# The second product of a time-mix stage as seven block products over pairs of units

**Trace summary.** The page is one execution under the profiler, slowest core; times in us unless marked ns, Lnnn a source line. Parts: engine busy times, 40 slices in busy tenths (PEclk is TensorE's granted clock), DMA queues, the critical chain, the costliest instruction groups (busy, mean ns, idle before and its releaser), DMA issues.

```text
span 723.5 us, 12712 instructions
## 1 busy us (share of the span) xinstructions
PE 718.9 (99%) x4230; PEld 676.7 (94%) x4230; DVE 473.0 (65%) x1245; ACT 325.4 (45%) x899; POOL 200.3 (28%) x354
## 2 busy tenths in 40 slices
PE   9999999999999999999999999999999999999998
PEld 7999999999999999999999999998888888888898
DVE  7988888875988875888884412347474655647361
ACT  6876544433544442544443331337353543527160
POOL 4876564333343332334432440210000000000000
PEclk9999999999999999999999999999999999999999
DMA  9965535542435544343531323012120111120201
GB/s 204 234 149 92 85 58 113 77 70 68 54 45 84 103 81 72 56 57 57 112 63 25 97 88 121 34 44 77 23 61 19 30 54 34 45 44 1 44 0 44
DMA packets 240751, 50.99 MB, mean 70 GB/s; under 512 B 221936, under 2 KB 237872, under 8 KB 240688
## 3 DMA queue, kind: packets, MB, share of 16 engines
q1 hardware_dynamic: 236368, 44.86, 32.9%
q0 software_dynamic: 1280, 4.72, 1.8%
q10 hardware_dynamic: 3040, 0.61, 0.5%
HBM read 37.17 MB, written 12.98 MB: 69 GB/s over the span
## 4 chain that ended last, share of the span: by engine, by line
PE 98%; DVE 1%; issue 0%; ACT 0%; POOL 0%; DVEq 0%; POOLq 0%
PE bank L889 21%; PE bank L905 21%; PE bank L971 14%; PE bank L993 11%; PE bank L801 5%; PE bank L980 4%; PE bank L769 4%; PE bank L877 4%; PE bank L842 3%; PE bank L1015 2%; PE bank L806 2%; PE bank L799 2%; PE bank L764 1%; PE bank L726 1%; PE bank L858 1%; PE bank L1002 1%
## 5 line engine op out<-in xcount | busy, mean ns | idle before, releaser
L1135 ACT ACTIVATE hid_hi<-bank 128x384 fp32r<-128x384 f32 x96 | 47.2, 492 | 117.5 <-PE bank L889 117.4
L1424 DVE SCALAR_TENSOR_TENSOR hid_lo<-bank,hid_hi 128x384 fp32r<-128x384 f32 x96 | 53.3, 555 | 68.2 <-ACT hid_hi L1135 67.3
L889 PE MATMUL bank<-u_hi,wch_hi 128*128 128x384 f32 x288 | 72.0, 357 | 0.0
L889 PE MATMUL bank<-u_lo,wch_hi 128*128 128x384 f32 x288 | 65.9, 336 | 0.0
L905 PE MATMUL bank<-hid_lo,wch_hi 128*128 128x384 f32 x288 | 65.6, 335 | 0.0
L889 PE MATMUL bank<-u_hi,wch_lo 128*128 128x384 f32 x288 | 65.6, 335 | 0.0
L905 PE MATMUL bank<-hid_hi,wch_hi 128*128 128x384 f32 x288 | 65.4, 334 | 0.0
L905 PE MATMUL bank<-hid_hi,wch_lo 128*128 128x384 f32 x288 | 65.4, 334 | 0.0
L633 POOL TENSOR_SCALAR_AFFINE_SELECT relu_k<-relu_k 128x256 f32<-128x256 f32 x72 | 29.3, 407 | 111.3 <-ACT relu_k L1117 111.3
L1100 ACT ACTIVATE x_hi<-bank 128x96 fp32r<-128x96 f32 x96 | 23.5, 245 | 78.3 <-PE bank L806 65.4
L1334 DVE SCALAR_TENSOR_TENSOR qs_lo<-qkd,rhead,qs_hi 96x128 fp32r<-96x128 f32 x144 | 50.8, 392 | 10.3 <-ACT qs_hi L1129 8.9
(11 more groups left out here) (202 smaller groups left out, 1741.2 us busy)
## 6 DMA issues: line engine op xcount, KB each, us to landing
w_raw<-in_moe_w_ch SPq DMA_DIRECT2D x12, 384.0 KB, 3.5
vt<-in_v SPq DMA_DIRECT2D x48, 72.0 KB, 2.3
x_scratch<-x_sum SPq DMA_DIRECT2D x18, 192.0 KB, 2.1
x_sum<-x_scratch SPq DMA_DIRECT2D x72, 48.0 KB, 2.2
out<-x_half SPq DMA_DIRECT2D x40, 64.0 KB, 1.9
qka_words<-in_alpha SPq DMA_DIRECT2D x49, 48.0 KB, 2.2
qka_words<-in_k SPq DMA_DIRECT2D x49, 48.0 KB, 2.3
qka_words<-in_q SPq DMA_DIRECT2D x49, 48.0 KB, 2.3
```

The lines of the kernel that those rows point to most:

```text
L889: mm = nc.tensor.matmul(dst, ch1_w(a, n % KC, jj), u[c][:, n % KC, half * HT:(half + 1) * HT], start=(n == 0), stop=(n == 3 * KC - 1))
L1135: nc.scalar.activation(dst, b_ring[t % 2][:, 0:HT], func).then_inc(tile_hi, 1)
L1424: ins = nc.vector.scalar_tensor_tensor(dst, src, 0.0, hi, ALU.max, ALU.subtract)
```

**Starting point.**

| | before |
|---|---|
| time, median of 3 runs | 725.35 us (725.28 to 725.4) |
| span of the profiled execution | 723.5 us (its own time is not among those listed) |
| PE busy | 718.9 us (99%) |
| DVE busy | 473.0 us (65%) |
| ACT busy | 325.4 us (45%) |
| POOL busy | 200.3 us (28%) |
| granted TensorE clock, mean | 1.000 |

**Computes.**

```python
def _moe2_ref(x, mu_k, mu_r, w_k, w_v, w_r):
    x_prev = np.concatenate([np.zeros((B, 1, D)), x[:, :-1, :]], axis=1)
    xk = mu_k * x + (1.0 - mu_k) * x_prev
    xr = mu_r * x + (1.0 - mu_r) * x_prev
    k = np.maximum(xk @ w_k, 0.0)                 # first product, 384 -> 1024
    v = k * k @ w_v                               # second product, 1024 -> 384
    r = 1.0 / (1.0 + np.exp(-(xr @ w_r)))         # the gate, 384 -> 384
    return (r * v).astype(np.float32)
```

**Modification.** The second product takes the units in pairs. With the pair's two units as rows, the two halves of d_ff as the inner dimension, and the output tiles 0 and 1 as columns, it is a product of 2 x 2 blocks, and it is made from seven block products of 12 matmuls; output tile 2 of each unit stays an ordinary product of 24. That is 132 matmuls for a pair, 48 behind its first unit and 84 behind its second. GpSimd makes the four sums of weight blocks in the first unit, and in each pair 16 sums of `k2` tiles; ScalarE makes their high halves, VectorE and GpSimd two low halves each of every four. The sums overwrite the slots of `k2` that TensorE has read. VectorE adds the products up. `k2` before its split is held for both units (24 tiles of SBUF words) instead of in two buffers. The last unit is in the same form as the others, and its outputs are turned and stored in blocks. The diff, cut to its core:

```diff
 # GpSimd
-            for n in range(WR_END, NALL):
-                split_lo(n)
-            store_x2(B - 1, 1)
+            def sum_weights(j):
+                a11, a12, a21, a22 = v_rows(j)
+                made = [sums_made[j % 2][:, k * P:(k + 1) * P] for k in range(4)]
+                pool.wait_ge(*late_loaded_of(j))
+                if j >= 2:
+                    pool.wait_ge(late_lo, 1 + 2 * (j - 1))
+                nc.gpsimd.tensor_tensor(made[0], a21, a22, ALU.add).then_inc(weights_summed, 1)
+                nc.gpsimd.tensor_tensor(made[2], a11, a21, ALU.subtract).then_inc(weights_summed, 1)
+                pool.wait_ge(weights_summed, 4 * j + 1)
+                nc.gpsimd.tensor_tensor(made[1], made[0], a11, ALU.subtract).then_inc(weights_summed, 1)
+                pool.wait_ge(weights_summed, 4 * j + 3)
+                nc.gpsimd.tensor_tensor(made[3], a12, made[1], ALU.subtract).then_inc(weights_summed, 1)
+            def late_low(j):
+                for n, (raw, hi, lo) in enumerate(late_parts(j)):
+                    pool.wait_ge(late_hi, 1 if j < 0 else 2 + 2 * j + n)
+                    nc.gpsimd.tensor_tensor(lo, raw, hi, ALU.subtract).then_inc(late_lo, 1)
+            def sum_k2(p):
+                un, base = 2 * p + 1, 4 * HF * p
+                a, e, c, d = ([sum_tile(q, k) for k in range(HF)] for q in (1, 3, 2, 0))
+                for k in range(HF):
+                    pool.wait_ge(k2_ready, NF * un + k + 1)
+                    nc.gpsimd.tensor_tensor(a[k], c[k], a[k], ALU.subtract).then_inc(k2_summed, 1)
+                for k in range(HF):
+                    pool.wait_ge(k2_lo, NF * un + HF + k + 1)
+                    pool.wait_ge(k2_summed, base + k + 1)
+                    nc.gpsimd.tensor_tensor(c[k], d[k], c[k], ALU.subtract).then_inc(k2_summed, 1)
+                    pool.wait_ge(k2_summed, base + HF + 2 * k + 1)
+                    nc.gpsimd.tensor_tensor(d[k], d[k], a[k], ALU.subtract).then_inc(k2_summed, 1)
+                for k in range(HF):
+                    pool.wait_ge(k2_summed, base + HF + 2 * k + 2)
+                    nc.gpsimd.tensor_tensor(e[k], d[k], e[k], ALU.subtract).then_inc(k2_summed, 1)
+            def sum_low(p):
+                for q in range(4):
+                    for k in range(2, HF):
+                        slot = sum_slot(q, k)
+                        pool.wait_ge(sum_hi, 4 * HF * p + HF * q + k + 1)
+                        nc.gpsimd.tensor_tensor(k2[1][:, slot, :], sum_tile(q, k), k2[0][:, slot, :], ALU.subtract)\
+                            .then_inc(sum_lo_g, 1)
...
+            late_low(-1)
+            for j in range(HF):
+                sum_weights(j)
+                if j > 0:
+                    late_low(j - 1)
+            late_low(HF - 1)
 # TensorE
-            def ff_down_wide(un, m):
...
-            def ff_down_last(m):
...
+            def down_first(p):
+                un = 2 * p
+                pe.wait_ge(k2_lo, NF * (un + 1))
...
+                product(bank[0], [(lambda n, t=t: plain_w(n, t, 0), t) for t in range(HF)]).then_inc(v_done, 1)
+                product(bank[1], [(lambda n, t=t: plain_w(n, t, 1), t) for t in range(NF)]).then_inc(v_done, 1)
+                pe.wait_ge(product_copied, p + 1)
+                product(bank[0], [(lambda n, t=t: plain_w(n, t, 0), t) for t in range(HF, NF)], onto=True)\
+                    .then_inc(v_done, 1)
+            def sum_product(p, q, dst, weight, frees):
+                for k in range(HF):
+                    pe.wait_ge(*((sum_lo_v, 8 * p + 2 * q + k + 1) if k < 2 else (sum_lo_g, 8 * p + 2 * q + k - 1)))
+                    mm = tile_product(dst, k, lambda n, k=k: weight(n, k), sum_slot(q, k))
+                    if frees and k < HF - 1:
+                        mm.then_inc(k2_read, 1)
                 mm.then_inc(v_done, 1)
+            def down_second(p):
...
+                for t in range(NF):
+                    for i, (a, c) in enumerate(PASSES):
+                        mm = nc.tensor.matmul(bank[2][:, 0:UT], plain_w(c, t, 1), k2[a][:, t, :],
+                                              start=(t == 0 and i == 0), stop=(t == NF - 1 and i == 2))
+                    if t < HF:
+                        mm.then_inc(k2_read, 1)
                 mm.then_inc(v_done, 1)
...
+                for k in range(HF):
+                    tile_product(b_acc[0], k, lambda n, k=k: sum_w(n, 3, k), HF + k)                        .then_inc(k2_read if k < HF - 1 else v_done, 1)
+                pe.wait_ge(gated, OUTS * p + 2)
+                sum_product(p, 0, bank[0], lambda n, k: sum_w(n, 1, k), True)
+                sum_product(p, 1, bank[1], lambda n, k: sum_w(n, 0, k), True)
+                sum_product(p, 2, b_acc[1], lambda n, k: sum_w(n, 2, k), False)
+                sum_product(p, 3, b_acc[2], lambda n, k: lone_w(n, k), False)
 # ScalarE
+            def late_high(j):
...
+                    act.wait_ge(weights_summed, 4 * (j + 1))
+                for raw, hi, _ in late_parts(j):
+                    nc.scalar.activation(hi, raw, ACT.Copy).then_inc(late_hi, 1)
             def unit_pass(un):
...
                 for j in range(NF + 1):
+                    if un == 1 and j == HF:
+                        act.wait_ge(late_lo, LATE)
                     if j < NF:
                         act.wait_ge(wk_done, NF * un + j + 1)
-                        act.wait_ge(k2_lo, NF * un + j + 1)
-                        nc.scalar.activation(relu_ring[j % 2], b_ring[j % 2][:, 0:UT], ACT.Relu)\
-                            .then_inc(relu_ready, 1)
+                        nc.scalar.activation(k2_raw(un, j), b_ring[j % 2][:, 0:UT], ACT.Relu).then_inc(relu_ready, 1)
                     if j >= 1:
                         act.wait_ge(k2_ready, NF * un + j)
...
+                        nc.scalar.activation(k2[0][:, j - 1, :], k2_raw(un, j - 1), ACT.Copy).then_inc(k2_hi, 1)
                     mix_for_gate(un, j)
+                    if un == 0 and j < HF + 1:
+                        late_high(j - 1)
+            def sums_high(p):
+                for q in range(4):
+                    for k in range(HF):
+                        act.wait_ge(*k2_read_by(p, q, k))
+                        act.wait_ge(k2_summed, sum_made(p, q, k))
+                        nc.scalar.activation(k2[0][:, sum_slot(q, k), :], sum_tile(q, k), ACT.Copy).then_inc(sum_hi, 1)
 # VectorE, behind the last products of a pair
+            def outputs_second(p):
...
+                dve.wait_ge(v_done, done + 5)
+                nc.vector.tensor_tensor(later_sum, b_acc[1][:, 0:UT], later_sum, ALU.add).then_inc(products_added, 1)
+                nc.vector.tensor_tensor(product_sum, b_acc[1][:, 0:UT], product_sum, ALU.add).then_inc(products_added, 1)
+                dve.wait_ge(products_added, added + 4)
+                gated_out(out0 + 2, later_sum)
+                dve.wait_ge(products_added, added + 5)
+                dve.wait_ge(v_done, done + 6)
+                nc.vector.tensor_tensor(product_sum, product_sum, b_acc[2][:, 0:UT], ALU.subtract).then_inc(products_added, 1)
+                dve.wait_ge(products_added, added + 6)
+                gated_out(out0 + 3, product_sum)
```

More of the change, by code:

```diff
@@ L45, in attention_mixer_channel_mix @@
     NF = FF // P
+    HF = NF // 2
+    OUTS = 2 * KC
+    SUMS = 6
+    PRODUCTS = 9
+    FIRST_PRODUCTS = 3
     HJ = 3
@@ L88, in wk_w, with plain_w, sum_w, lone_w @@
             return wtok[n][:, kt * FF + j * P:kt * FF + (j + 1) * P]
[L90 to L97, removed]
+        PLAIN = ((0, 2), (14, 16), (24, 26), (4, 28))
+        SUM_AT = (6, 18, 30, 10)
+        LONE = (22, 23, 34, 35)
+        def plain_w(n, t, last):
+            o = PLAIN[t % HF][t // HF] + last
+            return wch1[n][:, o * P:(o + 1) * P]
+        def sum_w(n, k, j):
+            o = SUM_AT[j] + k
+            return wch1[n][:, o * P:(o + 1) * P]
+        def lone_w(n, j):
+            return wch1[n][:, LONE[j] * P:(LONE[j] + 1) * P]
+        def wr_w(n, kt, m):
+            where, o = WR_AT[KC * kt + m]
+            return where[n][:, o:o + P]
         x = [sb(f"x_{n}", [P, NC, DM], F32R) for n in ("hi", "lo")]
-        h1 = [sb(f"h1_{n}", [P, KT, DM], F32R) for n in ("hi", "lo")]
-        u = [sb(f"u_{n}", [P, KC, S], F32R) for n in ("hi", "lo")]
         hid = [sb(f"hid_{n}", [P, HJ, HT], F32R) for n in ("hi", "lo")]
@@ L109, in attention_mixer_channel_mix @@
         qka = [qka_words[:, n * QKA:(n + 1) * QKA] for n in range(2)]
-        vt = [sb(f"vt{n}", [P, DM]) for n in range(2)]
+        v_words = sb("v_words", [P, 2 * DM])
+        vt = [v_words[:, n * DM:(n + 1) * DM] for n in range(2)]
         x_sum = sb("x_sum", [P, NC, DM])
@@ L130, in attention_mixer_channel_mix @@
         mixed = sb("mixed", [P, 2, HT])
-        h1_flat = [h1[n][:, :, :].rearrange("p a c -> p (a c)") for n in range(2)]
+        with ExitStack() as until_mixed:
```

(209 more changed lines are left out.)

186 lines of the change are left out of this document (108 added, 78 removed).

**Effect.** Change in run time: +5.5%.

The changed kernel takes 764.83 us (median of 4 runs, 764.62 to 765.91) against 725.32 us: a ratio of 1.0549, 95% interval 1.0534 to 1.0564, 39.5 us slower. The forecast was 725.0 us with a range to 728.8. The profiled execution took 764.62 us, with a span of 762.9 us.

The account below looks back on a forecast made before the run. The prediction took TensorE's back-to-back matmuls to bound the time-mix part. Its terms, -8.5 + 3 (tail) + 3.5 (first unit) + 1.8 (GpSimd in pairs) = -0.2 us, gave 725.0 us, range 720.8 to 728.8 us.

Parts of the forecast that it names:

- 36 fewer matmuls and the last unit's form save 8.5 us: Time-mix second product: 36 matmuls of 0.227 us leave TensorE's path, 8.2 us, and the last unit's form gives 0.3 us.
- GpSimd needs 31 us a pair at 1.29 us an instruction, just fails to keep pace, 1.8 us in all: Each pair, up to the last products: GpSimd's 16 sums and 8 low halves cost 0.6 us a pair, 1.8 us.
- The first unit waits 3.5 us for the sums of weights: Time-mix first unit: ScalarE's five more pairs of copies wait for GpSimd's weight sums; TensorE waits 3.5 us.
- The tail grows by 3 us: After the last block product: VectorE subtracts, gates and turns, about 3.3 us, and the turned store has two issues; +3 us.
- The strongest way to be slower, 729 us, is GpSimd's chain running late: GpSimd's chain 1.5 us a pair late and the first unit stalled 5 us: about 729 us; slower had chance 0.26.

**Why the prediction was wrong.**

The main cause of the 39.5 us: VectorE and GpSimd took turns where a VectorE instruction read two operands from SBUF while a GpSimd instruction did the same, and the change gave GpSimd 24 such instructions of 128x512 in each pair of units (a unit is 512 tokens), beside the time-mix stage's squares, mixes and low halves on VectorE, which are of just that kind. Both engines' chains came late, and by waiting for them, and by the lower clock behind the waits, TensorE lost 28.2 us in the pairs' block products (their last 60 matmuls), 4.4 us in the second units' first products and 8.5 us in the first unit's, 41.1 us in all. Eight unneeded GpSimd subtractions per second unit, added to the kernel before with nobody waiting for them, cost it 11.1 us; with VectorE's two-operand instructions cut to 32 columns the changed kernel fell by 39.7 us to 725.1 us with all of GpSimd's work in place, and of the 41.1 us only 2.3 were left, in the first unit; with GpSimd's sums of squared tiles cut to 32 columns it fell by 32.2 us to 732.6 us.

The Trainium skill says so in "SBUF — State Buffer", section "Who interferes with whom": a VectorE instruction with two SBUF inputs contends with a GpSimd instruction that reads SBUF, and one with at most one SBUF input, outside the two-port modes, does not. This case's trace agrees with both halves: with both operands in SBUF the same gating product took 1.52 us beside a GpSimd instruction and 0.69 us when GpSimd was done; with one operand in a PSUM bank it took 0.68 to 0.69 us, also while GpSimd was busy, and the transpose behind it, with one SBUF operand, 0.71 us either way. The same page calls the shared port an exclusive lock; here a turn of one instruction each takes 1.70 us, where 0.60 us (VectorE's distance from start to start when alone) and GpSimd's 1.29 us add up to 1.89, so all but about 0.2 us of the two instructions excluded the other.

Point by point:

- *36 fewer matmuls and the last unit's form save 8.5 us.* Right, 8.8 us by count (8.2 and 0.6): where nothing waited, the 60 matmuls of the block products took 13.60 us and the 48 that close a pair's first unit 10.91 us, 0.227 us each.
- *GpSimd needs 31 us a pair at 1.29 us an instruction, just fails to keep pace, 1.8 us in all.* This is the step that failed: the term of 1.8 us measured 32.6 us. The 1.29 us came from the splitting of weights ahead of the time-mix stage; of the six instructions of that size five ran while VectorE was idle, and the sixth beside a VectorE instruction with one operand in a bank. And VectorE's 0.69 us was taken to hold whatever GpSimd did. In the stage itself GpSimd's instructions took on average 1.5 to 2.25 us, VectorE's low halves of sums 1.7 us, both chains came late, and TensorE lost 28.2 us in the block products and 4.4 us in the second units' first products. At 1.29 us an instruction GpSimd keeps pace: with VectorE's two-operand instructions cut to 32 columns GpSimd's took 1.29 to 1.31 us, and TensorE waited for it nowhere in the block products. Of the 12.1 us by which the end of GpSimd's chain moved there in the first pair, only 0.6 us came from inputs that VectorE's shorter work handed over earlier.
- *The first unit waits 3.5 us for the sums of weights.* The right mechanism, mis-sized: 8.5 us. With GpSimd's sums of weights and their low halves cut to 32 columns 7.3 of them were gone; with VectorE's two-operand instructions cut, 2.3 us stayed, so most of the size came from turn-taking here too. GpSimd's small sums took up to 0.91 us beside VectorE instead of 0.46, and its 128x512 low halves 1.5 us.
- *The tail grows by 3 us.* It grew by 5.6 us. Behind the last matmul VectorE still added, gated and turned (transposed) the output before the last and then subtracted, gated and turned the last, 4.3 us instead of 0.7; and from there to the end of the span the turned blocks needed 4.2 us where the rows of before needed 2.2 (in the last 20 us 0.79 MB went in 6336 packets, before 0.80 MB in 721).
- *The strongest way to be slower, 729 us, is GpSimd's chain running late.* The chance of 0.26 for slower went to the right side, and GpSimd's chain was what came late, but the reason given for it was GpSimd's amount of work. Turn-taking was not among the rivals, though the trace of before had it. There, VectorE's mix step beside one of GpSimd's splits, 473 to 476 us:

```profile
473.32 1.85 POOL L583 TENSOR_TENSOR wch_lo<-x_sum,wch_hi 128x768 fp32r<-128x768 f32 x1 [1.27 <-ACT wch_hi L1049]
...
473.89 1.83 DVE L1486 SCALAR_TENSOR_TENSOR qkd<-qka_words,mu,qkd 128x512 f32<-128x512 f32 x1 [0.79 <-ACT qkd L1169]
```

That mix step takes 0.75 us elsewhere in the stage; here it ends 0.55 us after GpSimd's instruction, and another at 467.65 us took 1.84 us in the same way. The groups that the prediction read begin at 484 us, behind both rows, and even from 460 us on they would have shown only as a mean of 0.87 us: such rows have to be looked for in the timeline, at a place where both engines work.

- The granted TensorE clock, which the prediction did not count, took a part of the 28.2 us. In the windows of the changed kernel over the first pair's block products (start, end and length, TensorE's busy time first, and the granted clock third from the end) it is 1.00 at first, falls while TensorE waits 4.6 us for GpSimd (after waits of 1.5 and 0.7 us for VectorE), and is then 0.50, which is the 1.2 GHz level, until it rises again as the matmuls run on:

```profile
559.40:565.00 5.60, 3.78 (x16) 2.52 (x14) 5.60 (x4) 3.19 (x7) 5.52 (x5) 1.00 0.00 0
565.00:571.00 6.00, 1.09 (x3) 0.48 (x3) 5.97 (x6) 1.97 (x4) 6.00 (x5) 0.58 0.28 44
571.00:574.00 3.00, 2.94 (x6) 1.93 (x7) 2.20 (x2) 0.63 (x1) 3.00 (x2) 0.50 0.00 0
...
578.00:583.30 5.30, 5.30 (x25) 4.38 (x24) 5.06 (x6) 0.66 (x2) 3.52 (x4) 1.00 0.00 0
```

Over the three pairs TensorE is busy 17.11 + 16.32 + 16.41 = 49.8 us in these stretches for 40.8 us of matmuls at full clock: of the 28.2 us, some 9 us are matmuls that run longer after the waits and 19 us the waits themselves. With the sums of squared tiles cut, the clock stayed at 1.00 there and both parts were gone. In the first unit's first product the mean granted clock was 0.93, so its 8.5 us hold such a part too.

**What to carry to other kernels.**

An idle GpSimd is not free room for elementwise work when VectorE is busy with instructions that read two SBUF operands: count the two engines' times there as one sum (here 1.70 us for one 128x512 instruction of each, 0.60 + 1.1), and only where that sum fits beside TensorE move work over. Before moving it, look in the timeline for a place where both engines already run at once, and compare single instructions there with the group's mean. And a saving of 1.2% in matmuls has to pay for its tail as well: even with the turn-taking all but removed, the longer tail and the first unit's sums used most of it up (5.0 and 2.3 of 8.8 us), and the kernel came out level with before.

**What the runs showed of the hardware that was not expected.**

- Work that nobody waits for slowed the kernel: 24 GpSimd subtractions of 128x512, with no consumer, cost the kernel before 11.1 us.
- The exclusion goes by operands, not by engine load: VectorE's instruction with a bank operand kept its 0.68 to 0.69 us in the middle of GpSimd's sums, and the same line with two SBUF operands took 1.52 us beside GpSimd and 0.69 us without it.
- It lengthens either side: a GpSimd sum that met back-to-back VectorE instructions took 4.10 us, over three times its 1.29 us alone. It was done 1.16 us after the first pause of VectorE, which was 0.1 us long.
- Waits of some 5 us for GpSimd were followed by the granted clock at 0.50, with matmuls 0.43 us apart from start to start instead of 0.227.
